# Order of VectorE's side work in a routed expert kernel: the next tile list behind the chunk's low rows, ScalarE's upper copies one slot up

## The edit

On ScalarE, `upper_operands(t + 1)` stands at q == 1 of tile t, behind the hidden tile of q == 1, where it stood at q == 2. On VectorE, the instructions of `lay_out` that read the counts out of PSUM become `read_counts`. For the 11 chunks in the loop it is put in the taps, behind the sum of k == 4; `lay_out` itself, which was offered from slot 14, is offered from slot 25, behind the low rows and the shift of the next chunk's weights. For the first two lists and the last one both stand where they stood.

```diff
@@ -611,12 +611,11 @@
                         output_rows(t - 1)
                     if q < 2:
                         high_hidden(t, q + 2)
-                    elif t + 1 < TILES:
-                        if q == 2:
-                            upper_operands(t + 1)
-                        else:
-                            high_hidden(t + 1, 0)
-                            high_hidden(t + 1, 1)
+                    if q == 1 and t + 1 < TILES:
+                        upper_operands(t + 1)
+                    if q == 3 and t + 1 < TILES:
+                        high_hidden(t + 1, 0)
+                        high_hidden(t + 1, 1)
                     beside(ALONE + t // TPC, t % TPC * PAIRS + q)
             output_rows(TILES - 1)
 
@@ -697,8 +696,7 @@
                 v.scalar_tensor_tensor(pair[:, :, 1, :], raw2[e], f32(wscale[:, 2 * e + 1:2 * e + 2]),
                                        pair[:, :, 0, :], ALU.mult, ALU.subtract).then_inc(w2_low, 1)
 
-            def lay_out(n, at, tiles, final=False):
-
+            def read_counts(n, final=False):
 
                 dve.wait_ge(counts_done, n)
                 if final:
@@ -706,6 +704,10 @@
                     v.tensor_tensor(padrow[:, :], psCnt, eoff[:, 0, :], ALU.add).then_inc(padrow_ready, 1)
                 else:
                     ch.link(v.tensor_copy(cnt[:, :], psCnt))
+                yield 0.2
+
+            def lay_out(n, at, tiles, final=False):
+
                 ch.link(v.tensor_scalar(tilesi[:, :], cnt[:, :], T.bit_length() - 1, None, ALU.logical_shift_right))
                 ch.link(v.tensor_tensor(rem[:, :], tilesi[:, :], done[:, :], ALU.subtract))
                 ch.link(v.tensor_tensor_scan(ends[:, 1:], ones8[:, :], rem[:, :], 0.0, ALU.mult, ALU.add))
@@ -814,7 +816,7 @@
                         dve.sem_inc(taps_done, 1)
                     yield
 
-            def taps(n):
+            def taps(n, counts):
 
 
                 acc = y[:, :, :].rearrange("p c d -> p (c d)")
@@ -838,6 +840,8 @@
                     else:
                         sum_at = ch.put(add)
                     yield 1.67
+                    if k == 4:
+                        yield from counts
                     if k + 2 < K:
 
                         ch.wait(sum_at)
@@ -875,13 +879,15 @@
                 yield 0, normalise_w(ALONE)
                 for n in range(ALONE, CHUNKS):
                     first = (n - ALONE) * SLOTS
-                    yield first, taps(n)
-                    yield first + AT_COUNTS + 1, lay_out(n, sure(n - 1), TPC)
+                    yield first, taps(n, read_counts(n))
                     yield first + AT_LOW, low_rows(n)
                     if n + 1 < CHUNKS:
                         yield first + AT_SHIFT, shift_w(n + 1)
+                    yield first + AT_SHIFT, lay_out(n, sure(n - 1), TPC)
+                    if n + 1 < CHUNKS:
                         yield first + AT_NORM, scale_x(n + 1)
                         yield first + AT_NORM, normalise_w(n + 1)
+                yield SHARED * SLOTS + AT_COUNTS + 1, read_counts(CHUNKS, final=True)
                 yield SHARED * SLOTS + AT_COUNTS + 1, lay_out(CHUNKS, LAST_FROM, LAST, final=True)
 
             def gates(t):
@@ -950,6 +956,7 @@
             emit(shift_w(2))
             weight_scales(5)
             low_w1(4)
+            emit(read_counts(1))
             listing = lay_out(1, 0, sure(1))
             next(listing)
             emit(low_rows(1))
@@ -975,6 +982,7 @@
             low_w1(6)
             low_w2(6)
             next(taps_of[2])
+            emit(read_counts(2))
             emit(lay_out(2, sure(1), sure(2) - sure(1)))
             next(taps_of[2])
             weight_scales(7)
```

## What the kernel has to compute

```python
w = np.exp(weight_gen - weight_gen.max(-1)); w /= w.sum(-1) + 1e-09   # (4, 3584, 8 heads, 7 taps)
out = np.einsum('bshk,bskhg->bshg', w, x_unf)      # x_unf: the last 7 rows of x, heads of 24 columns
x = out.reshape(14336, 192)
noisy = x @ w_gate + np.log1p(np.exp(x @ w_noise)) * noise            # 8 experts
top2 = np.argpartition(-noisy, 2, axis=1)[:, :2]
top2_w = softmax over the two
for e in range(8):
    for k in range(2):
        mask = top2[:, k] == e
        h = np.maximum(x[mask] @ w1[e], 0.0)       # 192 -> 1024
        out[mask] += top2_w[mask, k, None] * (h @ w2[e])   # 1024 -> 192
```

## The kernel as it stood

| | |
|---|---|
| time, median of 3 (lowest to highest) | 1204.0 us (1203.73 to 1204.68) |
| time of the profiled execution / its span | 1204.37 us / 1202.5 us |
| TensorE busy | 1090.7 us, 91% |
| VectorE busy | 857.2 us, 71% |
| ScalarE busy | 659.6 us, 55% |
| GpSimd busy | 681.5 us, 57% |
| mean granted TensorE clock | 0.975 of full speed |

### Its profile

One profiled execution on the slowest core, in us unless ns is written; L12 is line 12 of the kernel. 1 busy time (PEld: TensorE's weight loads), 2 busy tenths in 40 slices (PEclk: granted clock), 3 DMA queues, 4 the chain that ended last, 5 costly groups with the idle time before them and its releaser, 6 DMA issues.

```text
span 1202.5 us, 35185 instructions
## 1 busy us (share of the span) xinstructions
PE 1090.7 (91%) x11426; PEld 936.1 (78%) x11426; DVE 857.2 (71%) x1757; ACT 659.6 (55%) x1211; POOL 681.5 (57%) x494
## 2 busy tenths in 40 slices
PE   5665798998999999999998999999999999999995
PEld 2332487888888888888888888888888999898895
DVE  5899698696977969689696978969698543333331
ACT  6854544656555564655656565565655554554452
POOL 1035457386674856758486675857658474433443
PEclk9787899999999999999999999999999999999998
DMA  9997344454565544645565455544653584533422
GB/s 303 274 324 222 101 75 112 66 118 74 80 113 65 126 69 77 119 78 114 66 121 75 78 117 69 123 69 81 118 75 65 69 153 68 65 55 52 54 25 24
DMA packets 213457, 124.24 MB, mean 103 GB/s; under 512 B 144663, under 2 KB 205615, under 8 KB 211630
## 3 DMA queue, kind: packets, MB, share of 16 engines
q1 hardware_dynamic: 168270, 75.39, 26.9%
q0 software_dynamic: 45024, 46.59, 26.9%
HBM read 38.85 MB, written 59.63 MB: 82 GB/s over the span
## 4 chain that ended last, share of the span: by engine, by line
DVE 49%; PE 32%; ACT 8%; issue 7%; DMA 2%; DVEq 1%; POOL 1%; ACTq 0%; SPq 0%; PEldq 0%; POOLq 0%
DVE hidden L899 13%; DVE prod L670 9%; DVE late L835 8%; PE psum L1131 5%; PE psum L1134 5%; PE psum L1133 4%; PE psum L1099 3%; PE psum L1102 3%; PE psum L1100 3%; PE psum L1101 3%; ACT junk L475 3%; PE psum L1114 2%; PE psum L1037 2%; DVE late L670 1%; PE psum L1058 1%
## 5 line engine op out<-in xcount | busy, mean ns | idle before, releaser
L406 POOL DMA_INDIRECT out_rows<-late,xg x238 | 390.9, 1642 | 362.2 <-ACT late L533 255.6
L899 DVE SCALAR_TENSOR_TENSOR hidden<-psum,hidden 128x512 f16<-128x512 f32 x476 | 313.2, 686 | 278.3 <-ACT hidden L511 274.3
L1131 PE MATMUL psum<-w2s,hidden 128*128 x1904 | 469.9, 247 | 0.8 <-DVE hidden L899 0.7
L1133 PE MATMUL psum<-w2s,hidden 128*128 x1904 | 469.0, 246 | 0.0
L1134 PE MATMUL psum<-w2s,hidden 128*128 x1904 | 468.9, 246 | 0.0
L511 ACT ACTIVATE hidden<-psum 128x512 f16<-128x512 f32 x476 | 270.9, 595 | 335.7 <-PE psum L1114 210.4
L1099 PE MATMUL psum<-st,w1s 128*128 128x256 f16 x832 | 227.5, 273 | 1.8 <-DMA st<-sorted_rows 1.1
L1101 PE MATMUL psum<-st,w1s 128*128 128x256 f16 x832 | 227.2, 273 | 0.0
L1100 PE MATMUL psum<-st,w1s 128*128 128x256 f16 x832 | 227.2, 273 | 0.0
L1102 PE MATMUL psum<-st,w1s 128*128 128x256 f16 x832 | 227.2, 273 | 0.0
L1131 PEld LDWEIGHTS psum<-w2s,hidden 128*128 128x128 f16 x1904 | 186.1, 98 | 27.0 <-issue 21.2
(11 more groups left out here) (182 smaller groups left out, 1312.3 us busy)
## 6 DMA issues: line engine op xcount, KB each, us to landing
xb<-in_x SPq DMA_DIRECT2D x12, 1344.0 KB
out_rows<-zeros SPq DMA_DIRECT2D x19, 576.0 KB
st<-sorted_rows SPq DMA_TRANSPOSE x312
st<-in_moe_w SPq DMA_DIRECT2D x5, 768.0 KB, 9.7
out_rows<-late,xg POOLq DMA_INDIRECT x238
wb<-in_weight_gen SPq DMA_DIRECT2D x14, 224.0 KB
w2s<-in_moe_w SPq DMA_DIRECT2D x3, 768.0 KB, 12.9
xg<-sorted_rows SPq DMA_DIRECT2D x119, 10.0 KB, 2.2
```

The costliest lines, as they stand in the source:

```text
L406: pool.indirect_dma_start(out=out, out_offset=bass.IndirectOffsetOnAxis(ap=xg[:, t % XB, s, E:E + 1].bitcast(I32), axis=0), in_=yo[t % NB] ...
L899: v.scalar_tensor_tensor(hl[:, hq, :].rearrange("p j t -> p (j t)"), psH[q][:, :], 0.0, hh[:, hq, :].rearrange("p j t -> p (j t)"), ALU.ma ...
L1131: nc.tensor.matmul(o, hh[:, j, hs], hi, start=(j == 0 and first), stop=False, skip_group_check=True)
L1133: nc.tensor.matmul(o, hh[:, j, hs], lo, start=False, stop=False, skip_group_check=True)
```

## Expected

TensorE's work takes longest in the main loop, but with gaps from waits. 1204 - 22 (low rows) - 6 (upper copies) + 1 (new hidden waits) = 1177 us, range 1168 to 1190.

## Measured

New time over old: 0.978, so faster.

The kernel after the change takes 1178.12 us (median of 4, 1177.41 to 1178.76), against 1204.34 us before (4 runs on the same chip): a ratio of 0.978, 95% interval 0.9764 to 0.9797. The profiled execution's span went from 1202.5 to 1175.9 us.

The account below looks back on a forecast made before the run.

Parts of the forecast that it names:

- second term: ScalarE's upper copies one slot up, before both squares near the chunk's end: 6 of TensorE's 12.9 us of waits go.
- first term: VectorE's layout put behind the low rows in each chunk: 22 of TensorE's 24.1 us of waits at transposes go.
- The layout in its new place costs nothing: On VectorE behind the low rows: the layout, not shortened, lands where VectorE idles 8.7 us for hidden tiles.
- The way to the other side: Late table delays next list's loads, earlier copies stop ScalarE: 3 to 4 us a chunk, near 1215 us; slower 0.03.

## Afterwards

### Why the prediction was right, and where its second term was wrong

**The main cause.** The gain is the order on VectorE: 3.4 us of layout (the list of the next 8 tiles) stood between the last tap sum and the low rows, and TensorE stood about 2 us in every group of 8 tiles for those low rows. With the layout's move alone, and ScalarE's copies left where they were, the kernel took 1174.05 us against 1203.24 before (0.9752). With 3.2 us of unused additions in the layout's old place, and the layout itself still late, it took 1206.6 us, and TensorE's waits for the low rows rose from 0.6 back to 24.8 us. With the same additions behind the low rows it took 1178.01 us, against 1178.12 without them. So it is neither VectorE's total work nor the time at which the table is written.

**The first term, the wait for the low rows: right in mechanism, too small in size.** I had taken 22 of TensorE's 24.1 us of waits for the low rows; 23.5 went. The same move brought more, since it ended something I hadn't priced: of the 29 us that the layout's move is worth alone, 3.4 are TensorE's clock. Before, the granted clock was 0.79 for 8 us and 0.86 for 12 us behind two of those waits; after, it stays at 1.00 at both places. Such values mean that part of the stretch ran at 1.2 instead of 2.4 GHz. The low rows were forecast to end 5.4 us after the last sum, behind one hidden residual (VectorE's low part of a hidden tile), and ended 5.0 after it, but behind three, for the last of which VectorE stood 1.11 us. So 3.4 us less work ahead of them brought them only 2.5 us nearer to the last sum. They end just as TensorE arrives.

**The layout in its new place costs nothing: right.** VectorE had 8.7 us of idle time from the low rows to the group's end; with the layout there 5.8 are left, and with another 3.2 us of unused additions 2.7, at the same kernel time.

**The second term, 6 us from the upper copies one slot up: wrong, in size and in sign.** The step that failed was the place of the wait. I took TensorE's 12.9 us for the upper copies to stand near the chunk's end, behind the first squares. The view that sums waits gives no place; single lines of the timeline do, and in the kernel before they show it in slot 3 of the next group:

```profile
874.78 0.28 PE L1114 MATMUL psum<-st,w1s 64*128 64x256 f16 x1 [1.15 <-ACT st L519]
```

There the copies' move leaves ScalarE's order as it was, because no side work of ScalarE lies between the old and the new place; the wait is 0.99 us with the copies moved, and why those 0.16 us went was not tried. The wait's cause is the softplus: ScalarE stands 2.6 us for VectorE's sum of the logits, with output rows, a hidden tile and the copies behind it. With the softplus issued one slot later, behind the moved copies, the wait is gone, and the kernel took 1160.79 us instead of 1178.12. The Trainium skill, "TensorE: Matmul & The Clock Gate", in the section "Architectural detail: the array is 16× 32×32, not 1× 128×128", says that ScalarE's and VectorE's queues are strictly first in, first out; the trace agrees, since the copies started only behind the activation that waited.

In the one place where the move does change ScalarE's order (slot 29) it puts 1.0 us of copies in front of a copy of transposed rows, for which TensorE now waits 0.26 us in each of 11 groups. So the second part costs: the layout's move alone is 0.28% faster than both, and the copies' move alone made the kernel before slower by 0.48% (1209.54 us). In the sum the too small first term (22 us forecast, 29 measured) and the wrong second one (6 us of gain forecast, about 3 of loss measured) cancelled: 28 - 1 = 27 forecast, 26.2 measured. That the total came so near is luck.

**The way to the other side** (a late table delays the first loads, and the copies, asked a slot sooner, stop ScalarE) didn't come. The table was written at 833.1 us. SyncE then stood 5.2 us for the chunk's scattered rows, and only behind that the first of these loads went out:

```profile
SPq L289 <- DMA sorted_rows<-st,pos: 5.2, 1, 5.2
839.42 3.77 SPq L292 DMA_TRANSPOSE st<-sorted_rows  x3
```

So it wasn't the table that held it. Ahead of the 119 copies ScalarE stood 0.7 us in all.

### What to carry to other kernels

Where a busy engine stands at one semaphore in every round, list what the releasing engine does between the input of the awaited work and that work; whatever isn't needed for it goes behind it, and its length matters little where that engine idles anyway. Locate each wait by its own lines in the timeline before moving anything: a sum by line doesn't tell in which slot it stands. On an engine that works in order, an instruction that waits for another engine belongs behind everything that is ready and awaited.

### What was not expected of the hardware

The same wait of about 2 us stood in each of the later groups of the kernel before (2.18 us at 348.69, 2.03 at 422.09), and yet the clock fell only at the first of these two. In the kernel after, a wait of 2.51 us for a hidden residual near the first tiles (149.49) brought no fall either. Each fall cost 1.7 us on top. With the same waits and 0.26 us more per group elsewhere, the copies' move alone had four falls, and the unused additions in the layout's old place three, where the kernel before had two. The Trainium skill, "TensorE: Matmul & The Clock Gate", section "Part 1: The HAM clock gate (the "warmup" mystery)", says that the clock follows how busy TensorE has been of late; the traces agree in so far as no fall stands in the loop of the kernels whose waits at the transposes are gone. Which of several equal waits brings a fall is left open.

A wait also costs a little more than the view of waits gives, since TensorE's matmuls overlap and the listed idle time begins at the modelled end of the last. The transposes of the kernel before started at 853.44 us, 2.20 us behind the matmul ahead of them; in the kernel after, without a wait, these two starts are 0.20 us apart. So the wait cost 2.00 us, and 1.93 are listed. For the copies the gap before the weight load is 1.26 us with the wait and 0.21 without: 1.05 us, where 0.99 are listed.
